# Half-length row fold, query copies only, and the first transform of four batches ahead of the second

### What is the reference?

```python
scores = scale * q @ k.T                         # block-causal mask, blocks of 64
x = softmax(scores) @ v                          # (4, 576, 512) after the heads are joined
u = x + real(fft(fft(x, axis=1), axis=2))
un = (u - mean(u)) / sqrt(var(u) + 1e-6)
x = u + maximum(un @ w_ch1, 0) @ w_ch2           # 512 -> 2048 -> 512
u = x + (x.T @ U @ V).T                          # rank 32, along the tokens
out = u + maximum(u @ w2_ch1, 0) @ w2_ch2
```

### What was edited?

The batch is folded along its rows too, so that the first transform needs three row tiles in place of five. The token order within the upper blocks of 64 is reversed by the host, five DMAs per batch bring the upper rows beside the lower ones in reversed order (fold_rev), and GpSimd adds or subtracts them between the two levels of the feature fold. Keys come doubled from memory and are no longer copied by DMA; only queries are. The batch buffer is laid out by row tile. The heads 2 and 3 are loaded later. The first transform of all four batches runs ahead of the second transform of any, into two sets of buffers, and the last pair's output transposes stand behind the first Nyquist product. GpSimd's code of the second transform (the rstd steps, the first weights and the additions to x_flat) is untouched.

```diff
+def fold_rows(t):
+    return (HD, P, HALF - HD - P)[t]
+
+
+def token_order():
+
+
+    order = np.arange(S)
+    for c in range(4, S // HD):
+        a = max(HD * c, HALF)
+        order[a:HD * c + HD] = order[a:HD * c + HD][::-1].copy()
+    return order
...
-        x_raw = sb("x_raw", [P, 2, PPB, NT, P], stack=weights_late)
-        fold_mid = sb("fold_mid", [P, PPB, 2, P], stack=weights_late)
+        x_raw = sb("x_raw", [P, 2, NT, PPB, P], stack=weights_late)
...
-        x_att = sb("x_att", [P, PAIRS, NT, P], stack=early)
+        x_att = sb("x_att", [P, PAIRS, FT, P], stack=early)
+        fold_mid = sb("fold_mid", [P, NT, PPB, P], stack=early)
+        fold_rev = sb("fold_rev", [P, FT, PPB, P], stack=early)
...
-            pe.wait_ge(high_copied[o], 32 * ((2 * p + h) // SLOTS + 1))
+            pe.wait_ge(high_copied[o], 16 * ((2 * p + h) // SLOTS + 1))
...
-            dve.wait_ge(rounded, 2 * (2 * p + h) + 1)
-            nc.vector.scalar_tensor_tensor(k_pair[0:HD, o, :], raw[0:HD, o, 0, :], SCALE,
-                                           k_pair[0:HD, o, :].bitcast(F32), ALU.mult, ALU.subtract
+            dve.wait_ge(rounded, 2 * (2 * p + h) + 2)
+            nc.vector.scalar_tensor_tensor(k_low[0:HD, o, :], raw[0:HD, o, 0, :], SCALE,
+                                           k_high[0:HD, o, :].bitcast(F32), ALU.mult, ALU.subtract
...
-                    sp.dma_start(k_mask[0:HD, o, :].bitcast(F32), k_pair[HD:P, o, :].bitcast(F32)
-                                 ).then_inc(high_copied[o], 16)
-                    sp.wait_ge(rounded, 2 * u + 2)
...
-                        for n in range(tiles.stop - tiles.start):
-                            sp.dma_start(
-                                x_flat[rows, f + tiles.start + n, :].rearrange("p (q c) -> p q c", q=PPB),
-                                x_raw[src_rows, b % 2, :, src_tiles.start + n, :]
-                            ).then_inc(xf_in, 16)
+                        sp.dma_start(x_flat[rows, f + tiles.start:f + tiles.stop, :],
+                                     x_raw[src_rows, b % 2, src_tiles, :, :].rearrange("p t q c -> p t (q c)")
+                                     ).then_inc(xf_in, 16)
...
+                def reverse(b):
+                    if b == 0:
+                        sp.wait_ge(cleared, 1)
+                    sp.wait_ge(folded, FOLD_STEPS * b + FOLD_LEVEL)
+                    for dst, src in ((fold_rev[1:HD + 1, 0:2, :, :], fold_mid[0:HD, 3:5, :, :]),
+                                     (fold_rev[0:1, 0:2, :, :], fold_mid[P - 1:P, 3:5, :, :]),
+                                     (fold_rev[HD + 1:P, 1, :, :], fold_mid[HD:P - 1, 3, :, :]),
+                                     (fold_rev[HD + 1:fold_rows(2) - 1, 0, :, :], fold_mid[fold_rows(2):P, 2, :, :]),
+                                     (fold_rev[1:HD, 2, :, :], fold_mid[HD:P - 1, 4, :, :])):
+                        sp.dma_start(dst, src).then_inc(reversed_in, 16)
...
                 load_head(0)
                 load_head(1)
-                load_head(2)
-                load_values(0)
-                load_head(3)
-                load_values(1)
                 for u in range(UNITS):
                     copy_high(u)
+                    if u == 1:
+                        load_head(2)
+                        load_values(0)
+                        load_head(3)
+                        load_values(1)
...
                 flatten(B - 2)
-                flatten(B - 1)
                 for half in range(2):
                     after(sp, pv_done[half], PAIRS - 1)
-                for j in range(4):
-                    load_w2(j)
                 sp.dma_start(model[:, :, :], model_tab).then_inc(small_tables, 16)
                 sp.dma_start(nyquist[:, :], nyq_tab).then_inc(small_tables, 16)
                 sp.dma_start(batch_sel[:, :], sel_tab).then_inc(small_tables, 16)
+                flatten(B - 1)
+                reverse(B - 1)
+                for j in range(4):
+                    load_w2(j)
...
-                    nc.gpsimd.tensor_scalar(k_pair[:, o, :], raw[:, o, 0, :], SCALE, 1.0, ALU.mult, ALU.mult
+                    nc.gpsimd.tensor_scalar(q_pair[:, o, :], raw[:, o, 1, :], 1.0, 1.0, ALU.mult, ALU.mult
                                             ).then_inc(rounded, 1)
-                    nc.gpsimd.tensor_scalar(q_pair[:, o, :], raw[:, o, 1, :], 1.0, 1.0, ALU.mult, ALU.mult
+                    nc.gpsimd.tensor_scalar(k_high[:, o, :], raw[:, o, 0, :], SCALE, 1.0, ALU.mult, ALU.mult
                                             ).then_inc(rounded, 1)
...
-                    if n == 2 * FOLD_PARTS:
-                        low, high = x_raw[:, b % 2, 0:2, :, 0], x_raw[:, b % 2, 2:4, :, 0]
-                        nc.gpsimd.tensor_tensor(x_att[:, q + 1:q + 3, :, 0], low, high, ALU.subtract
-                                                ).then_inc(folded, 1)
-                        nc.gpsimd.tensor_tensor(x_att[:, q:q + 4:3, :, 0], low, high, ALU.add).then_inc(folded, 1)
-                        return
-                    part, level = divmod(n, 2)
-                    tiles = slice(2 * part, min(2 * part + 2, NT))
-                    mid = fold_mid[:, :, 0:tiles.stop - tiles.start, :]
+                    x = x_raw[:, b % 2, :, :, :].rearrange("p t q c -> p q t c")
+                    mid = fold_mid[:, :, :, :].rearrange("p t q c -> p q t c")
+                    att = x_att[:, q:q + PPB, :, :]
+                    lower = mid[:, :, 0:FT, :]
+                    upper = fold_rev[:, ::-1, :, :].rearrange("p t q c -> p q t c")
                     if n == 0:
                         pool.wait_ge(norm_done, PPB * (b + 1))
-                    if b or n:
-                        pool.wait_ge(folded, FOLD_STEPS * b + 2 * n)
-                    if level == 0:
-                        low, high = x_raw[:, b % 2, 0:2, tiles, 1:P], x_raw[:, b % 2, 3:1:-1, tiles, P - 1:0:-1]
-                        sums, differences = mid[:, 0:2, :, 1:P], mid[:, 2:4, :, 1:P]
+                        nc.gpsimd.tensor_tensor(mid[:, 0:4:3, :, 0], x[:, 0:2, :, 0], x[:, 2:4, :, 0], ALU.add
+                                                ).then_inc(folded, 1)
+                        nc.gpsimd.tensor_tensor(mid[:, 1:3, :, 0], x[:, 0:2, :, 0], x[:, 2:4, :, 0], ALU.subtract
+                                                ).then_inc(folded, 1)
+                    if n < 3:
+                        tiles = (slice(3, 5), slice(1, 3), slice(0, 1))[n]
+                        low, high = x[:, 0:2, tiles, 1:P], x[:, 3:1:-1, tiles, P - 1:0:-1]
+                        nc.gpsimd.tensor_tensor(mid[:, 2:4, tiles, 1:P], low, high, ALU.subtract
+                                                ).then_inc(folded, 1)
+                        nc.gpsimd.tensor_tensor(mid[:, 0:2, tiles, 1:P], low, high, ALU.add).then_inc(folded, 1)
+                    elif n == 3:
+                        pool.wait_ge(reversed_in, 16 * REVERSE_DMAS * (b + 1))
+                        for a, c, op in ((0, 2, ALU.add), (2, 3, ALU.subtract), (3, 4, ALU.add)):
+                            nc.gpsimd.tensor_tensor(att[:, a:c, :, 0], lower[:, a:c, :, 0], upper[:, a:c, :, 0], op
+                                                    ).then_inc(folded, 1)
+                        nc.gpsimd.tensor_tensor(lower[:, 0:2, :, 1:P], lower[:, 0:2, :, 1:P], upper[:, 0:2, :, 1:P],
+                                                ALU.add).then_inc(folded, 1)
+                    elif n == 4:
+                        nc.gpsimd.tensor_tensor(lower[:, 2:4, :, 1:P], lower[:, 2:4, :, 1:P], upper[:, 2:4, :, 1:P],
+                                                ALU.subtract).then_inc(folded, 1)
+                        pool.wait_ge(folded, FOLD_STEPS * (b + 1) - 2)
                     else:
-                        low, high = mid[:, 0:4:2, :, 1:P], mid[:, 1:4:2, :, P - 1:0:-1]
-                        sums, differences = x_att[:, q:q + 4:2, tiles, 1:P], x_att[:, q + 1:q + 4:2, tiles, 1:P]
-                    nc.gpsimd.tensor_tensor(differences, low, high, ALU.subtract).then_inc(folded, 1)
-                    nc.gpsimd.tensor_tensor(sums, low, high, ALU.add).then_inc(folded, 1)
+                        low, high = lower[:, 0:4:2, :, 1:P], lower[:, 1:4:2, :, P - 1:0:-1]
+                        if n == 5:
+                            nc.gpsimd.tensor_tensor(att[:, 0:4:2, :, 1:P], low, high, ALU.add).then_inc(folded, 1)
+                        else:
+                            nc.gpsimd.tensor_tensor(att[:, 1:4:2, :, 1:P], low, high, ALU.subtract
+                                                    ).then_inc(folded, 1)
+                            pool.wait_ge(folded, FOLD_STEPS * (b + 1))
+                    if n == 2:
+                        pool.wait_ge(folded, FOLD_STEPS * b + FOLD_LEVEL)
...
-                                                 ACT.Copy).then_inc(ev_even, 1)
-                    if g == 0:
```

(140 more changed lines are left out.)

16 lines of the change are left out of this document (10 added, 6 removed).

### Where does the old version spend its time?

One profiled execution on the slowest core, in us unless ns is written; L12 is line 12 of the kernel. 1 busy time (PEld: TensorE's weight loads), 2 busy tenths in 40 slices (PEclk: granted clock), 3 DMA queues, 4 the chain that ended last, 5 costly groups with the idle time before them and its releaser, 6 DMA issues.

```text
span 1112.4 us, 17722 instructions
## 1 busy us (share of the span) xinstructions
PE 1089.9 (98%) x6100; PEld 948.8 (85%) x6100; DVE 393.1 (35%) x778; ACT 489.9 (44%) x1078; POOL 669.0 (60%) x597
## 2 busy tenths in 40 slices
PE   4999999999999999999999999999999999999998
PEld 3888887668999999899998996899999999999897
DVE  5898995345323222232232114233112121121211
ACT  5777775123443444344433433344434434444432
POOL 6578985433666666566665662465655665566564
PEclk9999999999999999999999999999999999999999
DMA  9769876801000000000000431000000000000000
GB/s 268 206 206 233 224 181 158 275 17 48 1 1 1 1 1 1 1 0 0 0 0 0 133 126 45 1 1 29 1 1 29 1 29 0 0 28 0 29 1 29
DMA packets 34219, 64.01 MB, mean 58 GB/s; under 512 B 3494, under 2 KB 12712, under 8 KB 34152
## 3 DMA queue, kind: packets, MB, share of 16 engines
q1 hardware_dynamic: 34072, 62.84, 19.8%
q10 hardware_dynamic: 80, 0.29, 0.1%
HBM read 44.25 MB, written 4.72 MB: 44 GB/s over the span
## 4 chain that ended last, share of the span: by engine, by line
PE 96%; DMA 2%; DVE 1%; SPq 1%; issue 0%; POOL 0%; ACT 0%; DVEq 0%; POOLq 0%
PE banks_ps L501 36%; PE banks_ps L515 36%; PE banks_ps L269 5%; PE banks_ps L400 4%; PE banks_ps L1144 4%; PE banks_ps L349 3%; PE banks_ps L1163 2%; PE banks_ps L639 2%; PE banks_ps L530 1%; DMA q_mask<-q_pair 1%; PE banks_ps L343 1%; PE banks_ps L1166 1%; PE banks_ps L421 1%; SPq L699 1%; PE banks_ps L1132 0%; DMA raw<-kq 0%
## 5 line engine op out<-in xcount | busy, mean ns | idle before, releaser
L555 POOL TENSOR_TENSOR w_lo<-w_raw,w_hi 128x512 fp32r<-128x512 f32 x192 | 248.8, 1296 | 266.5 <-ACT w_hi L551 266.5
L586 DVE SCALAR_TENSOR_TENSOR h_lo<-banks_ps,h_hi 128x384 fp32r<-128x384 f32 x192 | 107.0, 557 | 545.3 <-ACT h_hi L582 545.3
L564 POOL TENSOR_TENSOR w_lo<-w_raw,w_hi 128x512 fp32r<-128x512 f32 x192 | 247.4, 1289 | 42.5 <-ACT w_hi L560 41.2
L501 PE MATMUL banks_ps<-inT_hi,w_hi 128*128 128x384 f32 x768 | 260.6, 339 | 0.0
L501 PE MATMUL banks_ps<-inT_hi,w_lo 128*128 128x384 f32 x768 | 258.7, 337 | 0.0
L501 PE MATMUL banks_ps<-inT_lo,w_hi 128*128 128x384 f32 x768 | 257.8, 336 | 0.0
L515 PE MATMUL banks_ps<-w_hi,h_lo 128*128 128x512 f32 x576 | 227.8, 396 | 0.0
L515 PE MATMUL banks_ps<-w_lo,h_hi 128*128 128x512 f32 x576 | 227.4, 395 | 0.0
L515 PE MATMUL banks_ps<-w_hi,h_hi 128*128 128x512 f32 x576 | 224.9, 390 | 0.0
L582 ACT ACTIVATE h_hi<-banks_ps 128x384 fp32r<-128x384 f32 x192 | 94.5, 492 | 265.2 <-PE banks_ps L501 265.2
L560 ACT ACTIVATE w_hi<-w_raw 128x512 fp32r<-128x512 f32 x192 | 121.0, 630 | 155.5 <-PE banks_ps L515 155.5
(11 more groups left out here) (98 smaller groups left out, 1104.4 us busy)
## 6 DMA issues: line engine op xcount, KB each, us to landing
raw<-kq SPq DMA_DIRECT2D x32, 576.0 KB, 5.5
v_sb<-v_tiles SPq DMA_DIRECT2D x16, 320.0 KB, 5.8
k_mask<-k_pair SPq DMA_DIRECT2D x32, 144.0 KB, 4.3
q_mask<-q_pair SPq DMA_DIRECT2D x32, 144.0 KB, 5.0
w_raw<-w1a SPq DMA_DIRECT2D x16, 256.0 KB, 5.6
w_raw<-w2a SPq DMA_DIRECT2D x16, 256.0 KB, 5.7
w_raw<-w1b SPq DMA_DIRECT2D x16, 256.0 KB, 2.6
w_raw<-w2b SPq DMA_DIRECT2D x16, 256.0 KB, 2.9
```

The source lines that it names most:

```text
L501: m = nc.tensor.matmul(hid_ps[r][:, 0:CN], a[:, r, kd, :], b[:, parity, kd, :], start=kd == 0 and b is inT_hi and a is w1_hi, stop=kd == K ...
L555: nc.gpsimd.tensor_tensor(w1_lo[:, slab % 2, :, :], w1_raw[:, slab, :, :], w1_hi[:, slab % 2, :, :].bitcast(F32), ALU.subtract).then_inc(w ...
L564: nc.gpsimd.tensor_tensor(w2_lo[:, slab % 2, :], w2_raw[:, slab, :], w2_hi[:, slab % 2, :].bitcast(F32), ALU.subtract).then_inc(w2_lo_done, 1)
L586: nc.vector.scalar_tensor_tensor(h_lo[:, slab % 2, :], hid_ps[slab % 2][:, 0:CN], 0.0, h_hi[:, slab % 2, :].bitcast(F32), ALU.max, ALU.sub ...
```

### How long did it take before?

| | |
|---|---|
| median of three runs | 1113.85 us |
| profiled execution | 1114.33 us, span 1112.4 us |
| granted TensorE clock, mean | 1.00 |
| TensorE busy | 1089.9 us (98%) |
| start to the first matmul | 14.57 us, TensorE idle |
| 14.57 to 212.50 us | TensorE busy 193.23 of 197.93 us |
| 212.50 to 269.40 us | TensorE busy all of 56.90 us |
| 269.40 us to the end | TensorE busy 839.73 of 843.00 us |

### What was predicted before the run?

The prediction took TensorE, busy 98% of the span, to bound the kernel nearly everywhere. Its sum was 1113.85 - 4 - 20.4 + 7.5 + 4 = about 1101 us, range 1095 to 1107 us.

### Faster or slower?

The kernel now needs 2.8% more time.

The changed kernel takes 1144.57 us (median of four runs, 1142.25 to 1150.72) against 1114.06 us for the kernel before beside it: a ratio of 1.0279, 95% interval 1.0234 to 1.0324. It is slower by some 30 us.

The account below looks back on a forecast made before the run.

Parts of the forecast that it names:

- A slower TensorE after the 7.5 us pause would add a little: TensorE after its wait for the last batch's fold: possible slowdown, put at a little, outside the sum.
- First transform, 20.4 us to be saved: First transform: products over three row tiles take 1.70 us, not 2.83; sixteen products and two Nyquist products save 20.4 us.
- Wait for the last fold, 7.5 us: Before the last batch's first transform: TensorE arrives near 204 us, the fold ends near 211 us, 7.5 us of waiting.
- the prediction's own parts: Last batch's fold on GpSimd: level one 6.8 us, DMA wait some 4.5 us, four operations of 1.8 us each.
- GpSimd's rstd steps and first weights between the two second transforms, 4 us: Between two second transforms: GpSimd work formerly in the shadow of the second first transform now costs about 4 us more.
- Start, 4 us to be saved: Kernel start: the query copy TensorE waits for takes about 3 us instead of 7.13; 4 us counted as saved.
- The moved output transposes: Last pair's output transposes, moved behind the first Nyquist product: may take off one us, outside the sum.
- The way to a slower kernel that the prediction named: Attention: longer fold and DMA waits hold back GpSimd's splits some 1.5 us a pair, giving back 24 us: 1125 us.

### Why was the prediction wrong?

The main cause of the loss is TensorE's clock. The change makes TensorE stand empty for 9.66 us, waiting for the last batch's fold; the granted clock falls to 1.2 GHz there and stays so for 84 us of products, into the first of the MLP, which costs 37.9 us in the transforms. With extra products, whose results go nowhere, in that wait and in a later one for GpSimd, both waits as long as without them, the kernel took 1115.8 us instead of 1144.6, even with the kernel before (ratio 1.0007, 0.9995 to 1.0019).

The step that failed is "A slower TensorE after the 7.5 us pause would add a little". The wait itself was forecast. What it does to the work behind it was put at "a little" without a reason and left out of the sum; at 37.9 us it is the largest term of all. The Trainium skill, "TensorE: Matmul & The Clock Gate", section "What's actually happening", says that the low clock is the default state and that activity releases it. The traces agree for the start, where a score product of 288 columns takes 0.44 us at 9.70 us and 0.29 us at 13.39 us, and for ten plain fp32 products or 16 rounded ones put right behind the wait, which brought the clock back (1131.3 and 1130.0 us in all). This kernel's own stream did not bring it back: 79 us of its products, with no wait of TensorE between them, went by at the low clock. Why is open.

The other terms, point by point:

- First transform, 20.4 us to be saved: the mechanism held, the size was off. At full clock three tiles took 1.85 us, not 1.70, which is worth 17.6 us (16 x 0.98 and 2 x 1.0). The two lengths, 2.83 us for five tiles and 1.85 us for three, make some 0.49 us a tile and a fixed 0.39 us a product (an estimate from these two), which scaling by the number of tiles had missed.
- Wait for the last fold, 7.5 us: it was 9.66 us, and that it came so near is partly luck. The fold ended at 218.1 us, not 211, and TensorE came at 208.4 us, not 204, so two misses of 7.1 and 4.4 us offset each other. The reversing DMAs held GpSimd for 9.0 us where 4.5 had been put, an estimate that no row backed. Nor do the prediction's own parts reach 211: from 191 us, where the last rows were normalized before, 6.8 + 4.5 + 4 x 1.8 lead to 209.5 us.
- GpSimd's rstd steps and first weights between the two second transforms, 4 us: near, but not seen in the changed kernel, whose slower TensorE does not wait there. With the first wait filled it came up at 3.3 us, and brought 19 us of low clock of its own.
- Start, 4 us to be saved: the first matmul came 5.5 us earlier, but at the first transform the kernel was 0.3 us behind. In the first pair 3.4 us are lost: its output transposes begin at 29.15 us, before at 31.20. VectorE stands for a key of head 2 that now loads late; the maxima that come behind it in the program wait with it, and then TensorE. Attention from there to the fifteenth pair loses 3.0 us more, and 2.67 us is a wait for the last pair's values, whose load is issued behind the reversing DMAs of batch 2 and two tables. The timeline of the changed kernel shows the first of these:

```profile
14.24 0.67 POOL L834 TENSOR_SCALAR q_pair<-raw 128x576 fp32r<-128x576 f32 x1 [1.92 <-DMA raw<-kq]
...
15.58 0.75 DVE L481 SCALAR_TENSOR_TENSOR k_low<-raw,k_high 64x576 fp32r<-64x576 f32 x1 [2.68 <-POOL k_high L836]
...
16.26 1.27 DVE L312 TENSOR_REDUCE neg_max<-banks_ps 128x1 f32<-128x448 f32 x2
...
17.77 0.85 PE L367 MATMUL banks_ps<-ident,prob 128*128 128x128 f32 x6 [2.95 <-ACT prob L334]
```

- The moved output transposes were to take off one: two waits of TensorE of 0.61 and 1.14 us, ahead of the last transposes and of the first Nyquist product, are gone, so this held. The losses at the start hide it.
- The way to a slower kernel that the prediction named, GpSimd's splits held back by 1.5 us in every pair of attention (24 us), did not happen: from the first pair's output transposes to the fifteenth's it took 153.3 us, before 150.3. Most of these 3.0 us are lost between 105 and 118 us, where TensorE waits 0.6, 0.4 and 1.2 us, the last for a query copy; why was not followed up.

With both waits filled the change still does not pay. The stretch from the first transform to the MLP then took 73.7 us, before 76.1: 16.7 us less of products, against it the two filled waits of 9.6 and 3.4 us and 1.3 us of smaller losses. And it began 4.1 us later, behind a wait of 3.6 us for the last pair's values and 32 products at the low clock (5.6 us for 2.9). What the kernel would take without these is not shown. And the order is not what has to be undone: with only the second transform of batches 0 and 1 put back ahead, the kernel took 1138.5 us, since GpSimd's additions then stand behind the late fold, TensorE waits 5.9 us for them, and the clock is low for the next 62.5 us.

### What carries over to other kernels?

Price an empty wait of TensorE by the work behind it, not by its length: 9.7 us of waiting cost 38 us more in the products that followed. Before an engine is made faster, look for the first wait that it will now run into, and whether the stream behind that wait has brought the clock back anywhere in a trace. A cheap test of such a loss is to fill the wait with products that go nowhere: what comes back is the clock's, what stays is the wait's.

### What did the runs show of the hardware?

The clock fell in empty waits of 14.6, 9.7, 5.9 and 3.3 us alike, and what ran next decided what that cost. It did not fall in the changed kernel's wait of 2.67 us for the last pair's values. In the kernel before with only a wait of 14.6 us put in, the first product (4.8 us at the low clock) brought it back, and the whole kernel took 16 us more, little beyond the wait. In the changed kernel 79 us of shorter products did not bring it back. With the second transform of batches 0 and 1 put back ahead, it came back after 62.5 us, among products of the second transform, 5.6 us ahead of the MLP. So both kinds of product ran long at the low clock: 27.8 us of the first transform and 51.6 us of the second in the changed kernel, one behind the other.

The changed kernel's products hold the high clock where no empty wait comes before them: with both waits filled, the granted clock was 1.00 through both transforms. So in this kernel a stream that holds the clock was not enough to regain it. Which property of the stream keeps it low (the 0.39 us that a product takes beyond its tiles at full clock, its tiles of fewer rows, or the short products of the second transform) was not taken apart.
